# Two buffers for the row of alternating sums, a later first weight split, and later loads of x in a fused FFT and two-MLP kernel

## The diff under test

The row of alternating sums `m_row` gets two halves, used in turn, each with its own semaphore for its store. SyncE issues the first row's store ahead of the first two stage 1 stores, and the third first-weight load between these two. The first quarter of the second weights is split at the end of slot 1, not ahead of slot 0. The last four pieces of batch 1's x, and the last two quarters of the second weights, are asked for in slots 6 to 9, not ahead of the slots.

```diff
-WO_SLOT = {5: 1, 9: 2, 13: 3}
+WO_SLOT = {1: 0, 5: 1, 9: 2, 13: 3}
...
-... m_row = ... sb("m_row", [1, 512], F32)
+... m_row = ... sb("m_row", [1, 2, 512], F32)
...
             def store_m(t):
                 sp.wait_ge(m_done, t + 1)
-                sp.dma_start(m_dram[:, t * 512:(t + 1) * 512], m_row[:]).then_inc(m_out, 16)
+                sp.dma_start(m_dram[:, t * 512:(t + 1) * 512], m_row[:, t % 2, :]).then_inc(m_out[t % 2], 16)
             def load_m(t):
-                sp.wait_ge(m_out, 16 * (t + 1))
+                sp.wait_ge(m_out[t % 2], 16 * (t // 2 + 1))
...
-            for c in range(2):
-                store_stage1(c)
             store_m(0)
+            store_stage1(0)
             load_wi(2)
+            store_stage1(1)
             load_m(0)
             load_wo(0)
             store_m(1)
             store_stage1(2)
+            load_wi(3)
             load_m(1)
-            load_wi(3)
             load_x(NCH)
...
             for c in range(6, NCH):
                 store_stage1(c)
-            load_wo(2)
-            for c in range(NCH + 4, 2 * NCH):
-                load_x(c)
-                if c == NCH + 5:
-                    load_wo(3)
...
             def slot(g, j, bt):                 # SyncE
...
+                if 6 <= g < 10:
+                    load_x(NCH + g - 2)
+                if g in (6, 8):
+                    load_wo(g // 2 - 1)
...
             def fold_out(t, kind):              # ScalarE
...
-                    if t > 0:
-                        act.wait_ge(m_out, 16 * t)
-                    nc.scalar.copy(m_row[:], p_fold[t == 1][1][0:1, :]).then_inc(m_done, 1)
+                    if t > 1:
+                        act.wait_ge(m_out[t % 2], 16 * (t // 2))
+                    nc.scalar.copy(m_row[:, t % 2, :], p_fold[t == 1][1][0:1, :]).then_inc(m_done, 1)
...
             split_x1(0, True)                   # ScalarE
-            split_wo(0)
...
             nc.vector.tensor_copy(xm[:], p_se[:, PAIRS:2 * PAIRS]).then_inc(xm_in, 16)
-            split_wo(0)
```

More of the change, by code:

```diff
@@ L82, in fft_mlp_mlp @@
         early = ExitStack()
-        c_raw, f_raw, m_row = sb("c_raw", [P, 2, CW], F32), sb("f_raw", [P, P], F32), sb("m_row", [1, 512], F32)
+        c_raw, f_raw, m_row = sb("c_raw", [P, 2, CW], F32), sb("f_raw", [P, P], F32), sb("m_row", [1, 2, 512], F32)
         x_raw = [sb(f"x_raw{i}", [P, CH, D], F32, early) for i in range(6)]
@@ L116, in fft_mlp_mlp @@
         fold_done, fold_hi, fold_lo = sem("fold_done"), sem("fold_hi"), sem("fold_lo")
-        m_done, m_out, m_in = sem("m_done"), sem("m_out"), [sem(f"m_in{t}") for t in range(QUARTERS)]
+        m_done, m_out, m_in = sem("m_done"), [sem("m_out0"), sem("m_out1")], [sem(f"m_in{t}") for t in range(QUARTERS)]
         z_in, t_in = [sem("z_in0"), sem("z_in1")], [sem("t_in0"), sem("t_in1")]
```

## The program it belongs to

```
X = fft(fft(x, axis=1), axis=2).real       # x: 2 x 3008 x 256, fp32
t = X.reshape(6016, 256)
h = t @ w_in1                              # 256 -> 2048
g = where(h >= 1, h, where(h <= -1, 0, (h + 1)**2 / 4))
t = g @ w_out1                             # 2048 -> 256
h = t @ w_in2
out = maximum(0.01 * h, h) @ w_out2        # 6016 x 256
```

## Baseline

| | |
|---|---|
| three timed runs, median (lowest, highest) | 1025.94 us (1024.07, 1027.97) |
| the profiled execution: time, span | 1026.06 us, 1024.2 us |
| busy share of the span: TensorE | 98% |
| VectorE | 76% |
| ScalarE | 50% |
| GpSimd | 23% |
| mean granted TensorE clock (1 is full) | 0.991 |
| moved by DMA | 38.62 MB |

### Its profile

How to read it: one execution, slowest core, us unless ns; L and a number is a source line. 1 busy time by engine, 2 the same in 40 slices (tenths; PEclk the granted TensorE clock), 3 DMA queues, 4 the chain that set the end, 5 groups by cost and what they waited for, 6 DMA issues and landing times.

```text
span 1024.2 us, 17766 instructions
## 1 busy us (share of the span) xinstructions
PE 1005.7 (98%) x6018; PEld 883.7 (86%) x6018; DVE 780.0 (76%) x1503; ACT 512.8 (50%) x920; POOL 232.4 (23%) x184
## 2 busy tenths in 40 slices
PE   9799899999999999999999999999999999999997
PEld 4576788888888888888889889889888888889997
DVE  1699788877877877877887787787787787786654
ACT  4355555544544544544554554454554454454443
POOL 1000122222222222222222222222222222223210
PEclk9899999999999999999999999999999999999999
DMA  8872310100100100010010010010010010010000
GB/s 212 283 213 72 90 61 6 52 2 5 53 1 0 26 31 0 5 51 0 5 51 0 5 52 0 5 51 0 5 51 0 5 51 0 0 26 1 2 21 16
DMA packets 25243, 38.62 MB, mean 38 GB/s; under 512 B 3471, under 2 KB 16666, under 8 KB 25214
## 3 DMA queue, kind: packets, MB, share of 16 engines
q1 hardware_dynamic: 25214, 38.25, 13.2%
HBM read 25.76 MB, written 12.47 MB: 37 GB/s over the span
## 4 chain that ended last, share of the span: by engine, by line
PE 96%; DVE 1%; DMA 1%; ACT 0%; SPq 0%; issue 0%; DVEq 0%
PE p_h L448 25%; PE p_y2a L448 14%; PE p_y2b L448 14%; PE p_eo L448 14%; PE p_y1a L448 13%; PE p_y1b L448 13%; PE p_so L448 2%; PE p_se L448 1%; DMA alternating_sums<-m_row 0%; DMA x_raw<-x 0%; DVE h L898 0%; DVE g_lo L865 0%; DMA stage_scratch<-wraw 0%; DVE e_full L893 0%; DVE y_lo L932 0%
## 5 line engine op out<-in xcount | busy, mean ns | idle before, releaser
L426 POOL TENSOR_TENSOR g_lo<-g,g_hi 128x512 fp32r<-128x512 f32 x176 | 228.6, 1299 | 751.3 <-DVE g_lo L865 749.3
L746 ACT ACTIVATE g<-p_h 128x512 f32<-128x512 f32 (+1 forms) x184 | 109.1, 593 | 257.8 <-PE p_h L448 257.8
L893 DVE SCALAR_TENSOR_TENSOR e_full<-xm,w1m,p_eo 128x256 f32<-128x256 f32 x183 | 87.9, 480 | 176.5 <-PE p_eo L448 176.4
L753 ACT CAST g_hi<-g 128x512 fp32r<-128x512 f32 (+1 forms) x192 | 117.7, 613 | 182.0 <-DVE g L871 182.0
L925 DVE SCALAR_TENSOR_TENSOR h<-a,h 128x512 f32<-128x512 f32 (+1 forms) x192 | 158.4, 825 | 0.0
L737 ACT ACTIVATE a<-h,half 128x512 f32<-128x512 f32 (+1 forms) x192 | 137.0, 713 | 16.5 <-DVE h L916 16.4
L448 PE MATMUL p_h<-y_hi,wi_hi 128*128 128x512 f32 (+1 forms) x368 | 144.3, 392 | 0.8 <-ACT y_hi L779 0.8
L448 PE MATMUL p_h<-y_hi,wi_lo 128*128 128x512 f32 (+1 forms) x368 | 144.0, 391 | 0.0
L448 PE MATMUL p_h<-y_lo,wi_hi 128*128 128x512 f32 (+1 forms) x368 | 142.3, 392 | 0.0
L871 DVE TENSOR_TENSOR g<-p_h,g 128x512 f32<-128x512 f32 (+1 forms) x184 | 125.4, 681 | 8.8 <-ACT g L746 7.9
L898 DVE TENSOR_TENSOR h<-h,a 128x512 f32<-128x512 f32 (+1 forms) x192 | 130.0, 677 | 1.1 <-ACT a L737 1.1
(11 more groups left out here) (126 smaller groups left out, 2127.9 us busy)
## 6 DMA issues: line engine op xcount, KB each, us to landing
z<-stage_scratch SPq DMA_DIRECT2D x24, 256.0 KB, 3.2
out<-y_out SPq DMA_DIRECT2D x46, 128.0 KB, 2.3
x_raw<-x SPq DMA_DIRECT2D x16, 256.0 KB, 6.4
tw<-twid SPq DMA_DIRECT2D x24, 128.0 KB, 3.0
stage_scratch<-s SPq DMA_DIRECT2D x8, 384.0 KB, 3.1
wi_raw<-w_in SPq DMA_DIRECT2D x4, 512.0 KB, 6.9
wo_raw<-w_out SPq DMA_DIRECT2D x4, 512.0 KB, 8.9
wraw<-w_in SPq DMA_DIRECT2D x4, 512.0 KB, 4.8
```

The source lines that it names most:

```text
L426: nc.gpsimd.tensor_tensor(g2_lo[l2 % 2][:, 0:w], g2[l2 % 2][:, 0:w], f32(g2_hi[l2 % 2][:, 0:w]), ALU.subtract).then_inc(g2_lo_done, 1)
L746: nc.scalar.mul(g2[n2 % 2][:, 0:w], h2_bank(n2)[:, 0:w], 0.01).then_inc(leak_done, 1)
L753: nc.scalar.copy(g2_hi[n2 % 2][:, 0:w], g2[n2 % 2][:, 0:w]).then_inc(g2_hi_done, 1)
L893: nc.vector.scalar_tensor_tensor(e_full[n % 2][:], xm[:], w1m[:, f:f + 1], eo_bank(n)[:, 0:PAIRS], ALU.mult, ALU.add).then_inc(e_done, 1)
```

## Expected

TensorE was taken to set the pace over most of the span (98% busy), with VectorE full from 40 to 100 us; 1.9 + 1.2 - 0.5 + 0.8, about 3.5 us off, gave 1022.3 us, range 1018.5 to 1026.0.

## Measured

The kernel needs nearly the same time, 0.35% less.

The changed kernel takes 1023.11 us (median of 8 runs, 1018.56 to 1024.27), against 1025.24 us for the kernel before (8 runs, 1024.07 to 1027.97): ratio 0.9965, 95% interval 0.9952 to 0.9978. The profiled execution took 1023.81 us, with a span of 1022.0 us, 2.2 us less than before. Two of the eight runs stand apart: 1018.56 and 1018.61 us, both with a mean granted clock of 0.998, where the other six have 0.991 to 0.993.

The account below looks back on a forecast made before the run.

Parts of the forecast that it names:

- The way to the other side: Slots 1 to 3 or 11 to 17: late second weights or x hold ScalarE or TensorE, clock falls again; 1028 us, chance 0.06 slower.
- The idle time: TensorE, after its first weight folds near 27.7 us: idle time of 4.86 us shrinks by 1.9 to about 2.9 us.
- What frees ScalarE: ScalarE's copy of the second row of alternating sums: a second row buffer takes away its 1.94 us wait.
- The clock: Stage 2, 32.53 to about 37.7 us at 1.2 GHz: restarted earlier, part may precede the clock's fall; 1 to 1.5 us off.
- The split: First split of second weights, 1.22 us, moved from ahead of slot 0 to the end of slot 1: costs about 0.5 us net.
- The late loads: Late pieces of x leave the queue ahead of z's second load: VectorE's 0.74 us wait should go; 0.5 to 1 us off.

## Looking back

### Why the prediction was right in its sum, and wrong in two of its steps

The forecast was 1022.3 us, in a range of 1018.5 to 1026.0, most likely within 0.5% of before. Measured: 1023.11 us, ratio 0.9965 (0.9952 to 0.9978), 2.1 us less by the medians and 3.5 by the means. The forecast's terms, 1.9 + 1.2 - 0.5 + 0.8, add up to 3.4 (it said about 3.5). That the time came within 1 us is in part luck: the runs of the changed kernel lie between 1018.56 and 1024.27 us, by where the clock falls. The way to the other side that the forecast feared, weights or x landing late, didn't come about: in the trace of the changed kernel no engine but SyncE waits for a transfer from 40 to 116 us.

**The main cause.** The changed kernel is faster because ScalarE no longer waits for the first row's store, which is issued ahead of the two large stage 1 stores. So TensorE idles 2.80 us and not 4.86 ahead of stage 2, and stage 2 runs partly at 2.4 GHz (3.77 us, not 5.17, in the profiled executions). How much of this lasts depends on the late pieces of x, which no longer stand in the DMA queue ahead of the third row's store and the next z. With the row's part alone (two buffers and the early store, split and loads as before) the idle time fell to 2.80 us too, but VectorE then waited 4.96 us for z and the kernel took 1026.16 us against 1026.55 for the kernel before. With row and split changed and only the loads left early, it took 1024.23 us against 1026.85. With the loads and the split alone it took 1025.57 against 1026.55. With row and late loads together, and only the split left in its old place, it took 1020.84 us against 1026.85. So, by medians, 0.4 us for the row and 1.0 for the loads (with the split) stand against 6.0 us together. The intervals leave room: the ratio is 0.9969 to 1.0007 for the row, 0.9966 to 0.9998 for loads and split, and 0.9923 to 0.9967 together, and the changed kernel itself gained less in its own runs (0.9965).

**The idle time: right in size.** Forecast 1.9 us less, measured 2.06, and 2.80 us left in all five kernels whose first row is stored early and whose idle time isn't filled.

**What frees ScalarE: wrong.** The prediction said that a second row buffer takes ScalarE's wait away. With a single buffer, and the first row's store still ahead of the two stage 1 stores, the copy didn't wait, the idle time was 2.80 us, and the kernel took 1021.61 us, ratio 0.9932 (0.9906 to 0.9957). The store's new place is enough: it is issued at 27.15 in the changed kernel, the load that waits for it at 28.96, and the second copy starts at 30.00.

**The clock: right in size for the profiled run, a matter of chance from run to run.** Forecast 1 to 1.5 us, measured 1.40 in stage 2. But behind the same 2.80 us of idle time stage 2 took 5.50 us at the low clock throughout in one kernel, and 4.60, 4.07, 3.77 and 3.65 us in four others, whose clock fell ever later; with the idle time filled it took 2.95 us with no fall. With three products whose results nobody reads added to fill the idle time, the changed kernel took 1018.49 us, 3.1 us less than the single-buffer one, with all six runs at a granted clock of 0.998. Two of eight runs of the changed kernel had that clock without help and took 1018.6 us; of 40 runs of the kernel before, made beside these, none was above 0.995. The forecast had no later falls in it, and there are some. In the traces of the kernel before and of the changed kernel the clock falls again twice between 92 and 112 us (mean 0.88 from 86 to 115); with only the split left early it stayed at 1.00 there, behind the same work and gaps of TensorE, and the stretch was 2.9 us shorter (21.86 against 24.77). The Trainium skill, "TensorE: Matmul & The Clock Gate", under "What's actually happening", says that the window over which activity is judged is free-running and isn't reset when a kernel starts, so that the point of the transition varies with where in it the first matmul lands. These traces agree with such a chance: the low clock begins at different points behind equal idle times of 2.80 us.

**A term that was missing.** In the profiled execution of the changed kernel the first products of stage 1, at 6.9 us, took 2.04 and 1.74 us a group where before took 1.10 and 1.02, which set everything back by 1.71 us. The change doesn't touch them, and with the split early or the idle time filled the same products took 1.10 and 1.02 (1.09 and 1.02), so it isn't the code. It is why the trace shows 2.2 us less and not the 3.9 that the other terms give.

**The split: near, and not resolved.** Forecast a net cost of 0.5 us. In the changed kernel VectorE waited 1.08 us for TensorE where the split had stood, so slot 0 started no earlier for it (2.05 us from its first product to `e_full`, 2.06 before). With only the split put back the kernel took 1020.84 us, against 1021.61 for the one with a single buffer. Their intervals (0.9923 to 0.9967 and 0.9906 to 0.9957) overlap, so not even the sign of the split's cost is shown.

**The late loads: the step that was mis-sized.** The prediction read the 0.74 us wait for z in the trace of before, called its end 0.5 to 1 us, and added it to the rest, with nothing given back. But the queue doesn't move with TensorE: z was asked for at 60.24 before and at 62.16 with the row's part alone, although the slots started 1.6 us earlier there. With the loads put back ahead of the slots the kernel took 1024.23 us, ratio 0.9973 (0.9959 to 0.9987), 2.6 us over the single-buffer kernel; with the split in its old place too it took 1026.16, 5.3 us over the same kernel with late loads. By these medians the late loads were worth 2.6 to 5.3 us next to the earlier start, and about 1 us without it (that run had the moved split as well).

Open: how much of the 2.6 to 5.3 us is the wait for z in each run. The profiles show 1.22 and 4.96 us in one execution each, so landing times in the full queue may vary much, and the other executions left no trace. Whether the place of the fourth first-weight load, which the row's part alone doesn't have, plays a part wasn't tried. The changed kernel itself and its single-buffer twin were timed apart (ratios 0.9965 and 0.9932, intervals that overlap near 0.9955); which is nearer to the true gain wasn't settled, and against the 0.9965 the loads' share (0.9973 with the loads early) isn't shown at all.

### What to carry to other kernels

When an early wait is taken away, look in the trace for what the whole chain will meet next: a transfer that lands just in time is late once its consumer starts sooner, and a small wait (0.74 us here) can grow once the work ahead of it gets faster (4.96 us with the row's part alone). A small store that another load waits for goes ahead of large transfers in the same queue; that alone can make a second buffer needless. Idle time of TensorE is priced with the slower products behind it, and the price varies by run, so one trace shows only one case of it: compare the clock of both traces over the whole span before a difference is put down to the change.

### What the runs showed of the hardware that wasn't expected

- A 2 KB store issued behind eight pieces of x, with stores and weight loads among them, held its waiting load back for 11.8 us (49.53 to 61.30) with the row's part alone, 7.2 us (49.81 to 56.97) with row and split changed and the loads early, and 8.6 us in the kernel before. With four of the pieces later, in the changed kernel, it was 5.4 us. For the first row's store, ahead of the large stores, it was at most 1.8 us (27.15 to 28.96). The Trainium skill, "DMA: Bandwidth & Descriptors", under "Queues, rings and completion order", says that each DMA engine consumes descriptors in the order of its ring. These times fit that: the small store waits for what was issued ahead of it.
- Products whose results nobody reads, put into 2.8 us of idle time, made the kernel 3.1 us faster (1018.49 against 1021.61 us), and the spread of the runs, six of each, shrank from 5.3 us to 2.2.
- The granted clock of the profile doesn't tell all at the start. In the changed kernel the window from 7 to 10 us reads 1.00, while the two groups of products at 6.92 and 8.76 take 1.7 times as long or more:

```profile
7.00:10.00 3.00, 3.00 (x4) 1.39 (x5) 0.00 (x0) 0.00 (x0) 0.00 (x0) 1.00 1.03 243
```

  The same window of the kernel before has the same clock and twice as many records of products:

```profile
7.00:10.00 3.00, 3.00 (x8) 1.23 (x8) 0.00 (x0) 1.06 (x2) 0.00 (x0) 1.00 1.04 244
```

  So durations of like instructions, not the clock column alone, have to be compared there.
